# Attention worked in units of two tiles, with the values as the stationary operand

## The chip, the cores and the metric

The kernel runs on one core of a Trainium2 chip. The metric is the time of one execution on the device, in microseconds. Before the change it is 1089.62 us, the median of three runs (1089.47 to 1090.13).

## What is computed

Three stages follow each other: attention whose weights below a threshold are set to zero, a mixture of experts that sends each token to the best of 8, and a gated feed-forward. The change touches the first.

```python
# q, k, v: (4, 8, 576, 64)
scores = scale * np.matmul(q, k.transpose(0, 1, 3, 2))
thresh = np.max(scores, axis=-1, keepdims=True) - tau
scores = np.where(scores >= thresh, scores, -1000000000.0)
scores = scores - np.max(scores, axis=-1, keepdims=True)
attn = np.exp(scores)
attn = attn / (np.sum(attn, axis=-1, keepdims=True) + 1e-09)
return np.matmul(attn, v).astype(np.float32)
...
xn = x / (np.linalg.norm(x, axis=-1, keepdims=True) + 1e-06)
en = expert_emb / (np.linalg.norm(expert_emb, axis=-1, keepdims=True) + 1e-06)
logits = xn @ en.T / tau
expert_idx = np.argmax(logits, axis=1)
```

## The kernel before

Each engine runs its own instruction stream, in order, and the streams meet at semaphores. The code of `attention` (L154) writes all five streams out. The 32 heads are taken as 16 pairs (two sequences, the same head). A pair has 9 tiles of 128 queries against 576 keys: four of each sequence, and one "tail" tile with the last 64 queries of both. That makes 144 tiles, one after another.

A tile passes through these steps.

1. `scores_tile` (PE, L336, the product at L359): the queries, with their high and low parts on the two halves of the partitions, are stationary, and 288 key columns move at a time, once for `kt_hi` and once for `kt_lo`. That is 4 products in fp32r for a tile and 8 for a tail tile. They go to one of three score buffers of two PSUM banks each.
2. `max_tile` (DVE, L604): the row maximum (L607), then the threshold (L610).
3. `exp_tile` (ACT, L472, L476): the exponential with the maximum as bias.
4. `mask_tile` (DVE, L613, L618): what lies under the threshold becomes zero.
5. `probs_t` (PE, L364, L369): five products with the identity turn the 128x576 probabilities round, back into the tile's score buffer.
6. `transposed_out` (ACT, L479, L483): a copy of 640 columns to `prob_t`.
7. `values` (PE, L380, L401): the turned probabilities (128x128) are stationary, and 74 columns move: 64 of the values, 2 of ones, which give the row sum, and 8 of the product of values and expert embeddings, which give the token's logits. There are 5 chunks of keys, and each f32 product is two instructions in the trace, so 10 for a tile. A tail tile moves both sequences' columns, 148.
8. `values_out` (ACT, L492, L503): a copy to `o_sb`.

Once in a pair `own_values` (L372, L376) multiplies the next pair's values with the embeddings: 5 f32 products, 10 instructions, that move 16 columns each. `keys_hi` and `keys_scaled` (ACT, L529 and L534) and `split` (POOL, L816) prepare the next pair's keys and queries, `normalise` (POOL, L838) divides the finished pair by its sums, and `sums_inv` (DVE, L627) makes the reciprocals.

PE's order is written by hand in one loop: for tile g it issues `values(g - 2)`, `scores_tile(g + 2)`, `probs_t(g)`. ACT's is `transposed_out(g)`, `exp_tile(g + 2)`, `values_out(g - 1)`, and DVE's `max_tile(g + 1)`, `mask_tile(g)`. Beside the second half of the pairs DVE also takes the routing steps of the first half of the tokens (`early_routing`, L672). After the last tile DVE goes on with the routing of the rest (L1772), while PE has the first products of the experts (`hidden_products`, L1350) to fill the time.

Of the kernel before, what the change touches and what calls it, by code (L numbers as in the profile page):

```python
# [104 lines left out]
STEPS = PAIRS * TILES  # L105
HALF = SEQ // 2
Q_COLS = 2 * MAIN + 2 * 128
KEY_CHUNKS = 5
V_COLS = D + 2 + EXPERTS
OWN = slice(D + 2, D + 2 + EXPERTS)  # L110
SPARE = 2 * V_COLS + 2 * EXPERTS * KEY_CHUNKS
VE_AT = 3
KEYS_AT = 2
HI_AT = (4, 6)
SQUARES_AT = ((9, 0), (9, 8), (10, 0), (10, 5), (10, 7), (11, 0), (11, 8), (12, 0), (12, 7))
EARLY = 11 * TILES
RANKS_AT = EARLY + 4
TOKENS_AT = EARLY + 2 * TILES + 4
ROWS_AT_TILES = (EARLY + 3 * TILES + 4, EARLY + 3 * TILES + 5)
LAST = STEPS - TILES  # L120
NEXT_AT = (PAIRS - 3, PAIRS - 2)
# [6 lines left out]
def tile_at(g):  # L128

    p, t = g // TILES, g % TILES  # L130
    return t if p < PAIRS - 1 else (t + TILES - 1) % TILES


FUSED = 6
# [16 lines left out]
FILLERS = (3, 6, 3)  # L151


def attention(nc, block, sem, q, k, v, vt, emb, emb_t, w1, w2, x_rows, weights, ident, consts, early, token_of, xt, logit,  # L154
              squares, s_xrows):

# [7 lines left out]
    with ExitStack() as ctx:  # L164
# [13 lines left out]
        v_in = sb_above("v_in", [128, 3, KEY_CHUNKS, 2, V_COLS])  # L178
        qt = sb_above("qt", [128, 2, Q_COLS], F32R)
        emb_sq = sb_above("emb_sq", [128, FEAT])  # L180
# [11 lines left out]
        expo = sb("expo", [128, 3, SEQ])  # L192
        vt_in = sb_hole("vt_in", [128, KEY_CHUNKS * 128])
        prob_t = sb("prob_t", [128, 3, KEY_CHUNKS * 128])
        o_sb = sb("o_sb", [128, 2, TILES, V_COLS])
# [3 lines left out]
        own = sb_hole("own", [128, TILES, EXPERTS])  # L199
        share = sb_hole("share", [128, TILES, EXPERTS])  # L200
        es = sb("es", [EXPERTS, 4])
        neg_max = sb("neg_max", [128, TILES])
        thresh = sb("thresh", [128, TILES])
# [19 lines left out]
        s_half_q, s_half = sem("s_half_q"), sem("s_half")  # L223
# [4 lines left out]
        s_q = [sem(f"s_q{i}") for i in range(2)]  # L228
# [26 lines left out]
        def own_ps(p):  # L255

            g = TILES * (p - 1) + VE_AT
            return o_ps[g % 2][:, 2 * V_COLS:2 * V_COLS + KEY_CHUNKS * 2 * EXPERTS].rearrange("p (c n) -> p c n", c=KEY_CHUNKS)
# [1735 lines left out]
```

## Time and profile before

| | before |
|---|---|
| median of 3 runs | 1089.62 us |
| the profiled execution | 1089.68 us |
| span of the profile | 1088.0 us |
| PE busy, share of the span | 99% |
| PE weight load busy | 92% |
| DVE, ACT, POOL busy | 50%, 46%, 22% |
| granted TensorE clock | 1.000 |

The span runs from the first to the last instruction; 1.7 us of the execution lie around it. Matmuls are pipelined, so their lengths overlap: the time that one costs is the distance from its start to the next start, not its length.

### The profile page before, as it was taken

How to read it: one execution, taken by the hardware profiler on the slowest of the kernel's cores; microseconds unless marked ns; L12 is line 12 of the kernel's file. 1: busy time of each engine (PE TensorE's matmuls, PEld its weight loads, DVE VectorE, ACT ScalarE, POOL GpSimd, SP SyncE). 2: the span in 40 equal slices, each digit the busy share in tenths (PEclk: the TensorE clock that was granted, in tenths of full speed). 3: DMA queues.
4: the chain of work that ended last, by engine and by line, in shares of the span. 5: the costliest groups of instructions: out<-in, count | busy, mean ns of one | idle time of the engine just before them, and what ended most of it. 6: DMA issues, size and time to landing. Idle time of an engine off the chain costs nothing.

```text
span 1088.0 us, 19248 instructions
## 1 busy us (share of the span) xinstructions
PE 1077.7 (99%) x6773; PEld 998.0 (92%) x6774; DVE 548.3 (50%) x958; ACT 500.3 (46%) x882; POOL 237.0 (22%) x221
## 2 busy tenths in 40 slices
PE   9999999999999999999999999999999999999998
PEld 8999999999999788888888899999999999999997
DVE  6777677767777783555543544322322223223222
ACT  7678777877776663553452442221211212212212
POOL 6433653464332222221211100010100100100101
PEclk9999999999999999999999999999999999999999
DMA  7323324253302266665633322010010100100000
GB/s 248 129 87 112 116 87 164 73 190 140 126 23 66 71 241 215 203 203 193 220 117 121 119 93 68 1 59 1 22 38 1 58 0 0 58 0 1 30 1 29
DMA packets 36986, 101.26 MB, mean 93 GB/s; under 512 B 3049, under 2 KB 5737, under 8 KB 36913
## 3 DMA queue, kind: packets, MB, share of 16 engines
q1 hardware_dynamic: 30848, 78.95, 21.1%
q0 software_dynamic: 5904, 21.26, 5.8%
q8 instruction: 46, 0.75, 0.3%
q14 instruction: 28, 0.22, 0.1%
q10 hardware_dynamic: 160, 0.08, 0.0%
HBM read 85.32 MB, written 14.95 MB: 92 GB/s over the span
## 4 chain that ended last, share of the span: by engine, by line
PE 95%; DVE 2%; issue 1%; ACT 1%; ACTq 1%; DMA 0%; POOL 0%; DVEq 0%; POOLq 0%
PE o_ps L401 14%; PE hb L1402 14%; PE hp L1350 10%; PE yp L1372 10%; PE hp L1420 9%; PE scores L359 8%; PE scores L369 7%; PE gp L1402 7%; PE vp L1402 7%; PE xb L1420 5%; PE o_ps L376 2%; PE hb L1365 1%; PE xb L1338 1%; PE yp L1387 1%; DVE neg_max L607 0%
## 5 line engine op out<-in xcount | busy, mean ns | idle before, releaser
L401 PE MATMUL o_ps<-v_in,prob_t 128*128 128x74 f32 (+1 forms) x1440 | 181.0, 273 | 0.2 <-ACT prob_t L483 0.2
L401 PEld LDWEIGHTS o_ps<-v_in,prob_t 128*128 128x128 f32 x1440 | 173.9, 192 | 0.3 <-ACT prob_t L483 0.3
L607 DVE TENSOR_REDUCE neg_max<-scores 128x1 f32<-128x576 f32 x144 | 109.1, 757 | 85.8 <-PE scores L359 84.7
L483 ACT ACTIVATE prob_t<-scores 128x640 f32<-128x640 f32 x144 | 102.0, 709 | 74.9 <-PE scores L369 74.4
L618 DVE SCALAR_TENSOR_TENSOR expo<-scores,thresh,expo 128x576 f32<-128x576 f32 x144 | 116.4, 808 | 0.5 <-DVE thresh L610 0.5
L476 ACT ACTIVATE expo<-scores,neg_max 128x576 f32<-128x576 f32 x144 | 107.4, 746 | 0.4 <-DVE neg_max L607 0.4
L1325 POOL DMA_INDIRECT out<-stage,out_row x18 | 17.7, 986 | 397.8 <-ACT stage L1618 394.4
L369 PE MATMUL scores<-ident,expo 128*128 128x128 f32 x720 | 102.2, 273 | 0.9 <-DVE expo L618 0.9
L359 PE MATMUL scores<-kt_hi,qt 128*128 128x288 f32 x320 | 101.6, 334 | 0.7 <-ACT prob_t L483 0.4
L1402 PE MATMUL hb<-f_xt_hi,w_hi 128*128 128x384 f32 x288 | 97.4, 338 | 0.0
L1402 PE MATMUL hb<-f_xt_hi,w_lo 128*128 128x384 f32 x288 | 96.6, 335 | 0.0
L1402 PE MATMUL hb<-f_xt_lo,w_hi 128*128 128x384 f32 x288 | 96.5, 335 | 0.0
L359 PE MATMUL scores<-kt_lo,qt 128*128 128x288 f32 x320 | 89.1, 295 | 0.0
L1737 DVE TENSOR_TENSOR act_in<-gp,sig 128x384 f32<-128x384 f32 x36 | 20.1, 558 | 134.4 <-ACT sig L1605 134.4
L369 PEld LDWEIGHTS scores<-ident,expo 128*128 128x128 f32 x720 | 85.7, 140 | 2.0 <-DVE expo L618 1.9
L1737 DVE TENSOR_TENSOR act_in<-hb,sig 128x384 f32<-128x384 f32 x36 | 20.1, 558 | 127.4 <-ACT sig L1605 127.4
L1605 ACT ACTIVATE sig<-gp 128x384 f32<-128x384 f32 x36 | 17.7, 492 | 135.4 <-PE vp L1402 135.4
L1605 ACT ACTIVATE sig<-hb 128x384 f32<-128x384 f32 x36 | 17.7, 492 | 127.5 <-PE hb L1402 127.5
L835 POOL TENSOR_TENSOR kt_lo<-k_raw,kt_hi 128x1152 fp32r<-128x1152 f32 x15 | 39.6, 2642 | 159.6 <-ACT k_raw L534 159.6
L1609 ACT ACTIVATE st_hi<-s 128x384 fp32r<-128x384 f32 x70 | 36.7, 525 | 79.0 <-DVE s L1739 79.0
L1372 PE MATMUL yp<-w_hi,ht_hi 128*128 (+1 forms) x168 | 67.5, 402 | 0.5 <-DVE ht_lo L1720 0.5
L1372 PE MATMUL yp<-w_hi,ht_lo 128*128 (+1 forms) x168 | 65.8, 392 | 0.0
(322 smaller groups left out, 2423.1 us busy)
## 6 DMA issues: line engine op xcount, KB each, us to landing
stage<-in_moe_w SPq DMA_DIRECT2D x18, 1024.0 KB, 6.0
stage_more<-in_moe_w SPq DMA_DIRECT2D x14, 1024.0 KB, 8.4
q_raw<-in_q SPq DMA_DIRECT2D x15, 640.0 KB, 7.1
k_raw<-in_k SPq DMA_DIRECT2D x15, 576.0 KB, 6.2
v_in<-in_v SPq DMA_DIRECT2D x16, 370.0 KB, 3.0
ys<-y_out POOLq DMA_DIRECT2D x21, 256.5 KB, 3.3
vt_in<-in_vt SPq DMA_DIRECT2D x16, 320.0 KB, 2.9
stage<-in_moe_w_val SPq DMA_DIRECT2D x3, 1024.0 KB, 5.3
```

The source lines that it names most:

```text
L359: last = nc.tensor.matmul(scores[g % 3][:, half, 0:HALF], qt[:, par, c:c + 128], kt[:, par, keys], start=(m == 0 and kt is kt_hi), stop=(m ...
L369: last = nc.tensor.transpose(dst[:, 128 * c:128 * (c + 1)], expo[:, g % 3, key:key + 128], ident[:])
L401: last = nc.tensor.matmul(dst, prob_t[:, g % 3, 128 * c:128 * (c + 1)], src, start=(c == 0), stop=(c == KEY_CHUNKS - 1))
L476: nc.scalar.activation(expo[:, g % 3, :].rearrange("p (a c) -> p a c", a=2), scores[g % 3][:, :, 0:HALF], ACT.Exp, bias=neg_max[:, g % TIL ...
L483: nc.scalar.activation(prob_t[:, g % 3, :], scores[g % 3][:].rearrange("p a c -> p (a c)")[:, 0:KEY_CHUNKS * 128], ACT.Copy).then_inc(s_pt ...
L607: V.tensor_reduce(neg_max[:, t:t + 1], scores[g % 3][:, :, 0:HALF], mybir.AxisListType.XY, ALU.max, negate=True).then_inc(s_max, 1)
L618: V.scalar_tensor_tensor(probs, scores[g % 3][:, :, 0:HALF], thresh[:, t:t + 1], probs, ALU.is_ge, ALU.mult).then_inc(s_prob, 1)
L1350: last = nc.tensor.matmul(hp[:, half, :], xt[a][:, 128 * k:128 * (k + 1)], w[b][:, off:off + 512], start=(k == 0 and a + b == 0), stop=(k ...
L1372: last = nc.tensor.matmul(yp[:], ht[a][:, 128 * k:128 * (k + 1)], w[b][:, FEAT * k:FEAT * (k + 1)], start=(k == 0 and a + b == 0), stop=(k ...
L1402: last = nc.tensor.matmul(dst[:, 0:GT], w[a][:, 3 * (f // 4) + which, k, 128 * (f % 4):128 * (f % 4 + 1)], f_xt[buf][b][:, k, :], start=(n ...
L1420: last = nc.tensor.matmul(op[t], gated[a][:, 128 * t:128 * (t + 1)], w[b][:, 3 * (f // 4) + 2, f % 4, :], start=(f == 0 and n == 0), stop= ...
L1737: nc.vector.tensor_tensor(act_in[:], gp[f % 2][:, 0:GT], sig[:], ALU.mult).then_inc(s_prod, 1)
```

## The change

Attention goes in 72 units of two tiles instead of 144 tiles. Two pairs make a "couple" of 9 units: four units of the first pair's full tiles, one unit of the second pair's, then the unit with both pairs' tail tiles, then three more of the second pair.

- Buffers: two score buffers of four PSUM banks, each for a unit, in place of three of two banks and two output buffers. Tile 0 lies in columns 0 to 575 of the buffer and tile 1 in 1472 to 2047, so that both outputs of the turn fit, and the outputs of other units use the free part of the second bank.
- Scores: a tile's keys move as 512 and 64 columns, not 288 twice.
- Turn: 4 products for the first tile and 5 for the second, 9 for a unit in place of 10.
- Values: the values (128 keys x 64 features) are stationary and the turned probabilities move, 128 columns. The first tile's output goes to PSUM partitions 0 to 63, the second tile's to 64 to 127. The output is then features x tokens. `outputs_out` (ACT) copies it to `o_t`, and `turn_back` (PE) multiplies it with `back`, a matrix of the identity and the embeddings, which gives 2 x 72 columns with tokens on the partitions again, logits included. `turned_out` (ACT) copies those to `o_sb`. For a unit of tails the products take 64 columns each, and the turn back is four products.
- Row sums come from the mask's own accumulator (`accum_out`) on DVE.
- `own_values`, `own_out` and the `vt` input are gone; `v` has no columns of ones or logits.
- The keys are scaled on POOL (`scale_keys`), in halves, and ACT makes `kt_hi` alone, in halves.
- `early_routing` has the same steps in fewer places; the first rows are turned in four parts instead of two.
- At the end PE takes `values` of the last unit and the last two `turn_back` between the first products of the experts.

The core of the diff:

```diff
+def unit_tiles(u):
+    first, w = 2 * (u // PER_COUPLE), u % PER_COUPLE
+    if w < 4:
+        return [(first, 2 * w), (first, 2 * w + 1)]
+    if w == TAILS_AT:
+        return [(first, 8), (first + 1, 8)]
+    i = max(w - 5, 0)
+    return [(first + 1, 2 * i), (first + 1, 2 * i + 1)]
...
+        expo = sb("expo", [128, 2, 2 * SEQ])
+        prob_t = sb("prob_t", [128, 2, P_COLS])
...
-        scores = [ctx.enter_context(nc.psum_tensor(f"scores{i}", [128, 2, PSUM_BANK], F32)) for i in range(3)]
-        o_ps = [ctx.enter_context(nc.psum_tensor(f"o_ps{i}", [128, PSUM_BANK], F32)) for i in range(2)]
-        s_const = sem("s_const")
+        scores = [ctx.enter_context(nc.psum_tensor(f"scores{i}", [128, 4 * PSUM_BANK], F32)) for i in range(2)]
...
+        def made_ps(u):
+            host, at = (u + 1, PSUM_BANK) if u < UNITS - 1 else (u, SECOND_MAIN)
+            return scores[host % 2][:, at:at + 128]
+        def back_ps(u, n=2 * O_COLS):
+            host, at = {UNITS - 2: (UNITS - 1, 2 * PSUM_BANK), UNITS - 1: (UNITS - 1, SECOND_MAIN)}.get(u, (u + 2, PSUM_BANK))
+            return scores[host % 2][:, at + 128:at + 128 + n]
...
+            if w != TAILS_AT:
+                for c in range(KEY_CHUNKS):
+                    for slot, (p, t) in enumerate(tiles):
+                        at, chunk = probs_of(slot, c)
+                        last = nc.tensor.matmul(made_ps(u)[D * slot:D * (slot + 1), :], v_in[:, p % 2, chunk, t // 4, :],
+                                                prob_t[:, u % 2, at:at + 128], start=(c == 0), stop=(c == KEY_CHUNKS - 1))
+            else:
+                for slot, (p, t) in enumerate(tiles):
+                    for c in range(KEY_CHUNKS):
+                        for side in range(2):
+                            at, chunk = probs_of(slot, c)
+                            at += TAIL * side
+                            last = nc.tensor.matmul(made_ps(u)[D * side:D * (side + 1), TAIL * slot:TAIL * (slot + 1)],
+                                                    v_in[:, p % 2, chunk, side, :], prob_t[:, u % 2, at:at + TAIL],
+                                                    start=(c == 0), stop=(c == KEY_CHUNKS - 1))
+            last.then_inc(s_o, 1)
...
+            pe.wait_ge(s_o_t, u + 1)
+            if w != TAILS_AT:
+                last = nc.tensor.matmul(back_ps(u), o_t[:, u % 2, :],
+                                        back[:, tiles[0][0] % 2, :, :].rearrange("p s d -> p (s d)"), start=True, stop=True)
+            else:
+                for slot in range(2):
+                    for side in range(2):
+                        last = nc.tensor.matmul(back_ps(u)[:, O_COLS * slot:O_COLS * (slot + 1)], tails_t[:, slot, :],
+                                                back[:, slot, side, :], start=(side == 0), stop=(side == 1))
...
+                if u >= 2:
+                    pe.wait_ge(s_pt_sb, 2 * (u - 2) + 2)
...
+            def unit_scores(u):
+                scores_tile(2 * u, ((0, MAIN),))
+                scores_tile(2 * u + 1, ((MAIN, SEQ), (0, MAIN)))
+                if u == 2:
+                    pe.wait_ge(s_emb_2, 1)
+                elif u >= 3:
+                    pe.wait_ge(s_o_t, u - 2)
+                if u >= 4:
+                    pe.wait_ge(s_o_sb, u - 3)
+                scores_tile(2 * u, ((MAIN, SEQ),)).then_inc(s_scores, 1)
...
+                first, to = (0, 0) if slot == 0 else (MAIN, SECOND_MAIN - 128)
+                for c in range(4 if slot == 0 else KEY_CHUNKS):
+                    last = nc.tensor.transpose(scores[u % 2][:, to + 128 * c:to + 128 * (c + 1)],
+                                               expo[:, u % 2, first + 128 * c:first + 128 * (c + 1)], ident[:])
...
+            scores_tile(0, ((0, HALF), (HALF, MAIN), (MAIN, SEQ)))
+            embeddings_scale()
+            scores_tile(1, ((MAIN, SEQ), (0, MAIN))).then_inc(s_scores, 1)
+            keep_warm(FILLERS[2], scores[1][:, 0:PSUM_BANK], qt[:, 0, :])
+            unit_scores(1)
+            for u in range(UNITS):
+                probs_t(2 * u)
+                if u == UNITS - 1:
+                    turn_back(pe, u - 2)
+                probs_t(2 * u + 1)
+                if u >= 1:
+                    values(pe, u - 1)
+                if 2 <= u < UNITS - 1:
+                    turn_back(pe, u - 2)
+                if u + 2 < UNITS:
+                    unit_scores(u + 2)
...
+            def outputs_out(u):
+                act.wait_ge(s_o, u + 1)
+                if 1 <= u < UNITS - 1:
+                    act.wait_ge(s_turned, u)
+                if u % PER_COUPLE != TAILS_AT:
+                    last = nc.scalar.activation(o_t[:, u % 2, :], made_ps(u), ACT.Copy)
                 else:
+                    if u == TAILS_AT:
+                        act.wait_ge(s_tails, 1)
                     for side in range(2):
-                        rows = slice(TAIL * side, TAIL * (side + 1))
-                        last = nc.scalar.activation(o_sb[rows, p % 2, row_tile(t), :],
-                                                    o_ps[g % 2][rows, V_COLS * side:V_COLS * (side + 1)], ACT.Copy)
+                        rows = slice(D * side, D * (side + 1))
+                        last = nc.scalar.activation(tails_t[rows, :, TAIL * side:TAIL * (side + 1)],
+                                                    made_ps(u)[rows, :].rearrange("p (a t) -> p a t", a=2), ACT.Copy)
+                last.then_inc(s_o_t, 1)
...
+                        dst = o_sb[p % 2][:, row_tile(t):row_tile(t) + 2, :].rearrange("p t d -> p (t d)")
+                        last = nc.scalar.activation(dst, back_ps(u), ACT.Copy)
...
+            for u in range(UNITS):
+                transposed_out(2 * u)
+                if u + 1 < UNITS:
+                    exp_tile(2 * u + 2)
+                transposed_out(2 * u + 1)
+                if u + 1 < UNITS:
+                    exp_tile(2 * u + 3)
+                if u >= 1:
+                    outputs_out(u - 1)
+                if u >= 2:
+                    turned_out(u - 2)
+                for p in range(1, PAIRS):
+                    if u in keys_hi_at(p):
+                        keys_hi(p, keys_hi_at(p).index(u))
...
+                V.scalar_tensor_tensor(probs, tile_scores(scores, g), thresh[:, g % 4:g % 4 + 1], probs, ALU.is_ge, ALU.mult,
+                                       accum_out=sums[:, p % 2, row_tile(t):row_tile(t) + 1]).then_inc(s_prob, 1)
...
+            for u in range(UNITS):
+                max_tile(2 * u)
+                max_tile(2 * u + 1)
+                thresholds(u)
+                mask_tile(2 * u)
+                mask_tile(2 * u + 1)
+                if u == 0:
+                    embeddings_scaled()
+                for p in range(PAIRS - 1):
+                    if u == last_unit(p) + 1:
+                        sums_inv(p)
+                if u >= LAST_PAIR_FROM:
+                    last_sums_inv(u)
...
+            def scale_keys(p, half):
+                keys = slice(SEQ * half, SEQ * (half + 1))
+                pool.wait_ge(s_k[2 * (p % 2) + half], half_loaded(p, half))
+                nc.gpsimd.tensor_scalar(k_raw[:, p % 2, keys], k_raw[:, p % 2, keys], k_scale[:], None,
+                                        ALU.mult).then_inc(s_k_scaled, 1)
...
+            for j in range(COUPLES):
+                for p in range(2 * j + 2, min(2 * j + 4, PAIRS)):
+                    scale_keys(p, 0)
+                    scale_keys(p, 1)
+                    split(p, 0)
+                    split(p, 1)
+                    if p == FIRST_ROWS_AT:
+                        first_rows()
...
+            attended.values(pe, UNITS - 1)
+            hidden_products(w_in, range(0, 1), range(0, 1))
+            attended.turn_back(pe, UNITS - 2)
+            attended.turn_back(pe, UNITS - 1)
+            hidden_products(w_in, range(1, KC), range(0, 1)).then_inc(s_h0, 1)
```

## Rows read from the trace of the kernel before

**Rows 1.** The page, its part 1: busy time, share of the span, instructions.
```profile
PE 1077.7 (99%) x6773; PEld 998.0 (92%) x6774; DVE 548.3 (50%) x958; ACT 500.3 (46%) x882; POOL 237.0 (22%) x221
```
**Rows 2.** The page, part 4: shares of the chain that ended last.
```profile
PE 95%; DVE 2%; issue 1%; ACT 1%; ACTq 1%; DMA 0%; POOL 0%; DVEq 0%; POOLq 0%
```
**Rows 3.** Busy time by stretch; third column on: each engine's busy us, then PEclk.
```profile
6.10:360.30 354.20, 352.37 (x2990) 348.29 (x2988) 259.06 (x519) 266.00 (x525) 156.06 (x116) 1.00 0.34 117
150.00:300.00 150.00, 149.91 (x1279) 148.73 (x1277) 109.56 (x213) 115.75 (x235) 73.25 (x44) 1.00 0.38 129
```
**Rows 4.** Groups by form, 150 to 300 us: busy us, mean ns, idle before.
```profile
L401 PE MATMUL o_ps<-v_in,prob_t 128*128 128x74 f32 x544 | 67.3, 270 | 0.0
L369 PE MATMUL scores<-ident,expo 128*128 128x128 f32 x310 | 43.9, 272 | 0.0
L401 PE MATMUL o_ps<-v_in,prob_t 128*128 128x148 f32 x70 | 10.0, 289 | 0.0
```
**Rows 5.** Timeline of PE in mid-attention: start us, length us, work.
```profile
292.94 1.24 PE L401 MATMUL o_ps<-v_in,prob_t 128*128 128x74 f32 x10
293.97 0.38 PE L359 MATMUL scores<-kt_hi,qt 128*128 128x288 f32 x1
294.19 0.30 PE L359 MATMUL scores<-kt_lo,qt 128*128 128x288 f32 x1
294.32 0.30 PE L359 MATMUL scores<-kt_hi,qt 128*128 128x288 f32 x1
294.59 0.71 PE L369 MATMUL scores<-ident,expo 128*128 128x128 f32 x5
295.14 1.42 PE L401 MATMUL o_ps<-v_in,prob_t 128*128 128x148 f32 x10
296.30 0.39 PE L359 MATMUL scores<-kt_hi,qt 128*128 128x288 f32 x1
```
**Rows 6.** Timeline of PE around the product of values and embeddings.
```profile
305.38 1.23 PE L376 MATMUL o_ps<-emb,vt_in 128*128 128x16 f32 x10
306.46 0.38 PE L359 MATMUL scores<-kt_hi,qt 128*128 128x288 f32 x1
```
**Rows 7.** Timeline of PE: the last values, then products of 512 columns.
```profile
359.16 1.34 PE L401 MATMUL o_ps<-v_in,prob_t 128*128 128x74 f32 x10 [0.15 <-ACT prob_t L483]
360.61 0.39 PE L1350 MATMUL hp<-w_lo,xt_hi 128*128 128x512 f32 x1
360.84 0.40 PE L1350 MATMUL hp<-w_hi,xt_lo 128*128 128x512 f32 x1
```
**Rows 8.** Timeline of DVE and ACT beside Rows 5, then the routing's first step.
```profile
293.38 0.21 DVE L610 TENSOR_SCALAR thresh<-neg_max,tau_abs 128x1 f32<-128x1 f32 x1
293.51 0.81 DVE L618 SCALAR_TENSOR_TENSOR expo<-scores,thresh,expo 128x576 f32<-128x576 f32 x1
293.14 0.70 ACT L483 ACTIVATE prob_t<-scores 128x640 f32<-128x640 f32 x1
293.74 0.73 ACT L476 ACTIVATE expo<-scores,neg_max 128x576 f32<-128x576 f32 x1
294.36 0.23 ACT L503 ACTIVATE o_sb<-o_ps 128x74 f32<-128x74 f32 x1
361.26 0.23 DVE L1772 TENSOR_REDUCE best<-logit 128x9 f32<-128x72 f32 x1
```
**Rows 9.** Groups of DVE and ACT, 12 to 360 us (page's columns).
```profile
L607 DVE TENSOR_REDUCE neg_max<-scores 128x1 f32<-128x576 f32 x141 | 106.8, 758 | 85.8 <-PE scores L359 84.7
L529 ACT ACTIVATE kt_hi<-k_raw,k_scale 128x1152 fp32r<-128x1152 f32 x15 | 19.0, 1266 | 0.0
```
**Rows 10.** Groups of POOL, 12 to 360 us (page's columns).
```profile
L826 POOL TENSOR_TENSOR qt<-q_raw,qt 64x1280 fp32r<-64x1280 f32 x15 | 44.1, 2940 | 1.2
L824 POOL CAST qt<-q_raw 128x1280 fp32r<-128x1280 f32 x15 | 18.8, 1253 | 6.2 <-PE scores L359 4.1 <-DMA q_raw<-in_q 2.0
```
**Rows 11.** Timeline of PE at the start: the first turned probabilities.
```profile
10.16 0.76 PE L369 MATMUL scores<-ident,expo 128*128 128x128 f32 x5 [0.59 <-DVE expo L618]
```

More of the change, by code:

```diff
@@ new lines, in early_ranks @@
+        def early_ranks(pe):
+            pe.wait_ge(s_early, 6)
+            ranks = spare_ps(RANKS_AT, TILES * EXPERTS).rearrange("p (t e) -> p t e", e=EXPERTS)
+            last = nc.tensor.matmul(ranks, consts.below_b[:], early.onehot_b[:, 0:TILES, 1:PARTS], start=True, stop=False)
+            for d in range(1, TILES):
+                last = nc.tensor.matmul(ranks[:, d:TILES, :], consts.ones_b[:], early.onehot_b[:, 0:TILES - d, 1:PARTS],
+                                        start=False, stop=(d == TILES - 1))
+            return last
@@ new lines, in early_tokens, with early_rows_t @@
+        def early_tokens(pe):
+            pe.wait_ge(s_early, 19)
+            for t in range(TILES):
+                last = nc.tensor.matmul(spare_ps(TOKENS_AT, 2), early.row_b[:, t, :], early.pre_token_b[:, t, :],
+                                        start=(t == 0), stop=(t == TILES - 1))
+            return last
+        def early_rows_t(pe, u):
+            pe.wait_ge(s_pre, 16)
+            n = ROWS_AT_UNITS.index(u)
+            return nc.tensor.transpose(spare_ps(u, 128), early.x_pre[:, 128 * n:128 * (n + 1)], ident[:])
@@ L356, in scores_tile @@
                     for m, (c, key) in enumerate(todo):
[L357 removed]
                         for kt in (kt_hi, kt_lo):
[L359 removed]
+                            last = nc.tensor.matmul(score_cols(u, slot, key0, key1), qt[:, par, c:c + 128],
+                                                    kt[:, par, key + key0:key + key1],
@@ L537, in weights_hi, with keys_hi @@
+            def keys_hi(p, half):
+                keys = slice(SEQ * half, SEQ * (half + 1))
+                act.wait_ge(s_k_scaled, 2 * (p - 1) + half + 1)
+                if p >= 2:
+                    act.wait_ge(s_scores, last_unit(p - 2) + 1)
+                nc.scalar.activation(kt_hi[:, p % 2, keys], k_raw[:, p % 2, keys], ACT.Copy).then_inc(s_k_hi, 1)
             def weights_hi(c, half):
@@ new lines, in last_logits @@
+            def last_logits():
+                u = UNITS - 1
+                dve.wait_ge(s_o_sb, u + 1)
+                dve.wait_ge(s_last_inv, 2 * (u - LAST_PAIR_FROM) + 2)
+                dve.wait_ge(s_logit, logit_parts(PAIRS - 2))
+                for tile in range(*last_tiles(u).indices(TILES)):
+                    last = V.scalar_tensor_tensor(logit[:, TILES + tile, :], o_sb[1][:, tile, D:O_COLS], row_inv[:, 1, tile:tile + 1],
+                                                  logit[:, TILES + tile, :], ALU.mult, ALU.add)
+                last.then_inc(s_logits, 1)
@@ L880, in _ @@
-            normalise(PAIRS - 2)
-        return Attended(s_x, s_o_sb, s_logits, s_last_inv, s_xt_hi, s_xt_lo, s_sq)
+            pool.wait_ge(s_tau_done, 3)
+            scale_keys(1, 0)
+            for par in range(2):
+                nc.gpsimd.tensor_copy(back[:, par, :, 0:D], ident[:].rearrange("p (s d) -> p s d", s=2))
+            pool.wait_ge(s_emb_2, 1)
+            turning_back(0)
+            turning_back(1)
+            nc.gpsimd.tensor_copy(qt[:, 0, tails], q_raw[:, 0, tails]).then_inc(s_first_rest, 1)
@@ L885 @@
+            for u in range(LAST_PAIR_FROM, UNITS):
+                normalise_unit(u)
+        return Attended(s_x, s_o_sb, s_logit, s_logits, s_xt_hi, s_xt_lo, s_sq, values, turn_back)
 @dataclass
@@ L895 @@
     squares: object
+    values: object
+    turn_back: object
 BEHIND_ROWS = 480
```

714 lines of the change are left out of this document (316 added, 398 removed).

## The prediction

> **What bounds the kernel now.** I read the page's first part first: PE is busy for 99% of the span at DVE 50%, ACT 46% and POOL 22% [rows 1], and the chain that ended last is 95% PE [rows 2]. Then the stretches: from the first scores (6.1 us) to the end of the last values (360.3 us) PE is busy for 352.4 of 354.2 us, in mid-attention for 149.9 of 150, at the full granted clock, while DVE has 73% and ACT 77% [rows 3]. So attention costs what PE's queue costs, and a busy share says nothing of whether a product is a dear one. For that I go to the timeline and take the distance between starts.
>
> The turn, 128 columns in f32: (0.71 - 0.27) / 4 = 0.109 us each [rows 4, 5]. Values with 148 columns moving: (1.42 - 0.289) / 9 = 0.126 us, with 74 columns (1.24 - 0.270) / 9 = 0.108, and with 16 columns 1.08 / 10 = 0.108 [rows 4 to 6]. So a product never comes cheaper than 0.108 us, the load of 128 stationary columns, and above that an f32 stream costs 0.126 / 148 = 0.85 ns a column. The 74 columns would need 0.063 us alone: 1.03 us of a tile's 2.20 is mostly load. In fp32r, 288 columns cost 0.13 and 512 cost 0.23 [rows 5, 7].
>
> **The sum before.** A tile is 295.14 - 292.94 = 2.20 us: values 1.03, scores 0.62, turn 0.55 [rows 5]. A tail tile has 1.16 in place of 1.03 and four more products of 0.134: 0.67 more. `own_values` is 1.08 [rows 6]. Two pairs: 18 x 2.20 + 2 x 0.67 + 2 x 1.08 = 43.1 us, times 8 = 345 of the 354 us; the rest is the fill and the routing's small products, which stay.
>
> **The change, PE's work in a unit of two full tiles.**
> - Turn: 9 x 0.109 = 0.98 (before 1.10).
> - Scores: 4 products of 512 columns at 0.23, and 4 of 64. The trace has no fp32r product so narrow. Its stream alone, scaled from the 288, would be 0.03, its load 0.108; the load is paid by every product I see, also by the one of 16 columns, so I take 0.108: 0.92 + 0.43 = 1.35 (before 8 x 0.134 = 1.07). This part is a loss of 0.28.
> - Values: 20 instructions (5 chunks, 2 tiles, 2 each), 128 columns moving: 0.109 of stream each, and a load of only 64 columns, 0.054. The trace has no product on half of the columns. Below: if the halves stream at the same time, 10 x 0.109 = 1.09. Queue order allows that: the second pass of one half can run beside the first of the other. Above: one after another, 20 x 0.109 = 2.18, and with a load that does not hide 20 x 0.163 = 3.3. I take 1.10, since the outputs, the stationary columns and the loads of the two halves are disjoint and the four loads of a chunk (0.22) just fit under its two streams (0.22). Before it was 2 x 1.03.
> - Turn back: 2 passes of 144 columns at 0.85 ns: 0.25, new.
> - Going from f32 to fp32r: the first distance is 0.22 instead of 0.13, 0.04 of it won back ahead [rows 5]: 0.05, once in a unit.
> - Going into the halves and out of them: not in the trace. Below: nothing. Above: the array runs empty, 0.272 - 0.109 = 0.163, and the next load cannot go ahead, 0.108: 0.27. The nearest row is the change of type above, 0.05 to 0.09; I take 0.10, twice: 0.20.
>
> Sum: 0.98 + 1.35 + 1.10 + 0.25 + 0.05 + 0.20 = 3.93 against 4.40.
>
> The unit of tails: its 40 value instructions move 64 columns (0.054) and load 64 (0.054), the loads one after another: 2.2. Scores are double, 2.70. The turn back is 8 instructions at the load's 0.108, 0.86. Over a plain unit it costs 1.1 + 1.35 + 0.61 = 3.06 more.
>
> A couple: 9 x 3.93 + 3.06 = 38.4 against 43.1, or 4.7 us, times 8 = 37 us.
>
> **Does PE still set the pace?** What loops over the engines now: exponential of tile 1 (0.73), 0.05 to DVE, its mask (0.81), the accumulator's read, the next unit's first maximum (0.76), its exponential (0.62 to the next start), the copy of the turned tile 1 (0.60), and the exponential again [rows 8, 9]. The accumulator's read isn't in the trace: between nothing and 0.21, the length of the one-column threshold; I take 0.13, the distance from that to the mask. The loop is 3.7 us, 0.2 under PE's 3.93. The scores of unit u + 2 wait for the copy of unit u's second turn; behind that turn PE has values and turn back, 1.35 us and more, against 0.16 of drain, 0.70 of copy and 0.05: just hidden. The last 64-column product waits also for both output copies of ACT; it stands 1.1 us later still, so these have until then. Queued behind these waits on PE is the whole next unit. ACT's own work in a unit is four large instructions (0.5 to 0.62 each) and two copies near 0.25, 2.9 us, and 0.63 (half of 1.27, [rows 9]) in the four units of nine with `keys_hi`: under 3.6. DVE has 2 x 0.76 + 2 x 0.81 + 0.13 + 0.26 = 3.5. POOL gets the scaling: 1152 columns between 1.13 (the cast's rate) and 2.65 us (the subtraction's) a pair [rows 10], so 18 to 42 us on its 156 us, in about 320: it hides, at nothing. On SP's queue `vt` is gone and the values of a pair now stand behind the next pair's keys and queries, whose wait is for a split some four units before the values are due (16 us); that hides too, and costs what it is late by if POOL falls behind. Each of these is hidden by PE's 3.93 alone; if PE's unit falls below 3.7, the loop is late next.
>
> **Start and end.** At the start the whole first unit must be scored before its first maximum, and the second turn waits behind the first; the turn at 10.16 us [rows 11] comes some 0.7 later, and the first two units run at the loop's latency: +2 us. At the end the last two units have no scores to fill PE: 2.3 us of work in a loop of 3.5, 2.4 us idle, where before the last three tiles lose about 1.5: +1. From the last mask to the start of the routing (361.26, [rows 8]) copy, turn back and copy come in, +1.2 us, but PE has `hidden_products` (0.23 each) until then: nothing. So 37 - 3 = 34 us. The profiled execution took 1089.68 us, the median 1089.62, so the span's 1088.0 with 1.7 around it stands for both: 1089.7 - 34 = **1056 us**.
>
> **Two rules of the Trainium skill.** It says (TensorE: Matmul & The Clock Gate, Part 3, "What overlaps and what doesn't") that a weight load overlaps a running matmul only where the row group differs. The trace disagrees: 148 columns cost 0.126 us, not 0.126 + 0.108, and all use every row. By the rule the value products would be the 3.3 us above, and the time is that of rival 4. It also says (TensorEngine Tiling (Array Packing), Key Properties) that changing the tiling mode drains the engine. No row here shows a change of mode; by that rule the two changes cost the upper price, and the time is that of rival 2.
>
> **The rivals.**
> 1. Leaving and entering the halves costs nothing: 0.20 less, times 72 = 14 us; the loop (3.7) then holds it from going lower: 1042 us. For it: the turn and the values follow each other in [rows 5] without a gap. Chance 0.12.
> 2. Both changes empty the array: 0.54 in place of 0.20, times 72 = +24 us: 1080 us. A longer loop (0.3 more from waits and a dear accumulator read would give 4.0, +7 us) goes in the same direction. Chance 0.16.
> 3. The halves don't run together, so the change makes PE's work dearer: values at 2.18, +1.08 in 64 units = +69, 1125, or 1111 if then the changes of arrangement are free; 1118 us. It decides against the change from 1.10 + 34 / 64 = 1.63 us of values a unit. For it: the trace has never two products streaming at once; every distance in [rows 5] is one full stream or load. Chance 0.17.
> 4. As 3, and loads don't hide in the halves: 3.3 - 1.1 = 2.2 us in 64 units, +141 us: 1197 us. Against it the 0.126 us. Chance 0.02.
> 5. Gains and losses cancel within 0.2% (2.2 us, about what a measurement of this kernel can tell from no change): 0.01.
>
> **How the numbers follow.** The forecast, 1045 to 1068 us, has 0.52. The range that leaves out no more than 2 in 10 takes in rival 1 to 1038 and rival 2 whole, and leaves out 3 and 4: 1038 to 1090. Faster: 0.52 + 0.12 + 0.16 less a little at the edge, and so 0.79; same 0.01; slower 0.20.
>
> **What would show it.** In the profile after: value instructions of the two halves starting in pairs, a chunk's four in 0.22 us (against 0.44); the distance from the last turn to the first values, and from the last values to the turn back, 0.2 and not 0.38 or more; the 64-column scores at 0.108; units 3.9 us apart, tails 7.0 in all; idle time of PE in attention under 3%, with the loop's waits on ACT's `prob_t` copy the first to appear; the expert and feed-forward stages as before. A distance above 0.16 between value products of different halves makes the prediction wrong at once.

## The result, and the profile after

The changed kernel takes 1086.17 us (median of 7 runs, 1081.61 to 1087.11) against 1090.1 for the kernel before (7 runs, 1089.47 to 1092.13): a ratio of 0.9958, with a 95% interval of 0.9942 to 0.9973. That is faster by 3.9 us, where 34 were forecast. The profiled execution took 1086.33 us, with a span of 1084.3. The page's part 1 and the shares of the chain that ended last, to be held against [rows 1, 2]:

```profile
PE 1054.4 (97%) x6895; PEld 932.6 (86%) x6896; DVE 576.3 (53%) x1008; ACT 476.8 (44%) x874; POOL 302.4 (28%) x337
```
```profile
PE 90%; DVE 6%; issue 2%; ACT 1%; DVEq 0%; DMA 0%; ACTq 0%; POOL 0%; POOLq 0%
```

PE works 23 us less (1077.7 to 1054.4), though part of that work now runs at half the clock, and its share falls from 99 to 97%; DVE's share of the chain goes from 2 to 6%. PE now waits for something. The stretches of mid-attention say how much (columns as in [rows 3]):

```profile
100.00:150.00 50.00, 46.97 (x448) 40.81 (x445) 41.76 (x78) 34.59 (x72) 31.82 (x30) 0.93 0.39 130
150.00:200.00 50.00, 46.36 (x432) 40.15 (x430) 42.56 (x72) 33.26 (x71) 34.73 (x30) 0.93 0.21 71
```

Before, PE was busy for 149.91 of 150 us at a granted clock of 1.00 [rows 3]; now it stands still for 3.0 and 3.6 us in 50, at 0.93. The waits of PE from 12 to 340 us (total us, times, longest us) name whom it waits for:

```profile
PE scores L507 <- DVE expo L702: 14.1, 5, 3.0
PE scores L478 <- ACT prob_t L562: 6.8, 7, 2.1
```

The first line is four waits of 3.03 us and one of 2.0 us at the start: the turn waits for DVE's mask. I had named ACT's copy `prob_t` as the first wait to appear; it is there, but second. A normal unit and one of the four, in the timeline of PE (start us, length us, work):

```profile
187.18 1.20 PE L507 MATMUL scores<-ident,expo 128*128 128x128 f32 x9
188.31 1.31 PE L394 MATMUL scores<-prob_t,v_in 128*64 128x128 f32 x20
189.55 0.51 PE L416 MATMUL scores<-back,o_t 128*128 128x144 f32 x2
189.84 0.47 PE L478 MATMUL scores<-kt_hi,qt 128*128 128x512 f32 x1
...
191.19 0.55 PE L507 MATMUL scores<-ident,expo 128*128 128x128 f32 x3
...
202.42 2.18 PE L507 MATMUL scores<-ident,expo 128*128 128x128 f32 x9 [3.03 <-DVE expo L702]
204.54 2.40 PE L394 MATMUL scores<-prob_t,v_in 128*64 128x128 f32 x20
206.87 0.85 PE L416 MATMUL scores<-back,o_t 128*128 128x144 f32 x2
```

The unit from 187.18 to 191.19 is 4.01 us. The one at 202.42 begins after 3.03 us of standing still, and its turn and values then take nearly twice as long (2.18 for 1.20, 2.40 for 1.31). The stretches around it (columns as above) show why:

```profile
199.80:201.50 1.70, 0.00 (x0) 0.00 (x0) 1.64 (x1) 0.00 (x0) 1.70 (x2) 1.00 1.00 258
201.54:208.37 6.83, 5.95 (x34) 5.08 (x35) 4.92 (x11) 2.91 (x6) 3.28 (x2) 0.50 0.98 341
208.40:215.00 6.60, 6.60 (x58) 5.82 (x57) 4.10 (x8) 3.37 (x7) 2.49 (x3) 1.00 0.02 5
```

PE is at 2.4 GHz, stands still from 199.4 us on, and is granted 1.2 GHz for the 6.83 us from 201.54 on. What DVE and POOL did meanwhile (their timelines, DVE's first):

```profile
195.40 1.42 DVE L686 TENSOR_REDUCE neg_max<-scores 128x1 f32<-128x576 f32 x2 [0.20 <-PE scores L478]
196.86 4.57 DVE L692 TENSOR_SCALAR thresh<-neg_max,tau_abs 128x2 f32<-128x2 f32 x1
201.54 0.82 DVE L702 SCALAR_TENSOR_TENSOR expo<-scores,thresh,expo 128x576 f32<-128x576 f32 x1
```
```profile
196.72 0.20 POOL L924 COPY back<-emb 128x16 f32<-128x16 f32 x1
196.87 4.54 POOL L929 TENSOR_TENSOR w_lo<-stage,w_hi 128x2048 fp32r<-128x2048 f32 x1
```

The threshold, a sum over two numbers in each partition, takes 4.57 us, and ends when POOL's subtraction of 2048 columns ends (196.87 + 4.54 = 201.41, 196.86 + 4.57 = 201.43). In all four places its start stands 0.01 us ahead of POOL's, and it waits all the same. DVE counts as busy all the while: the wait stands inside the duration of the instruction, and no view lists it as idle time. Whoever reads shares alone sees DVE at 53% and no cause. The group (busy us, mean ns), after and before; before, each of the 144 took 212 to 215 ns, also the eight that begin and end inside one of POOL's four subtractions of 2048 columns:

```profile
L692 DVE TENSOR_SCALAR thresh<-neg_max,tau_abs 128x2 f32<-128x2 f32 x72 | 56.8, 789 | 2.5
```
```profile
L610 DVE TENSOR_SCALAR thresh<-neg_max,tau_abs 128x1 f32<-128x1 f32 x144 | 30.8, 214 | 5.1
```

Of the 72 thresholds 48 take over 0.24 us. 41 of them end 0.02 to 0.03 us after an instruction of POOL (subtractions and casts for the most part). The other seven stand beside POOL's scaling of the keys (1.72 us each, two in a row) and end 0.96 to 0.97 us before the instruction under way does, as here, DVE first:

```profile
175.93 0.67 DVE L692 TENSOR_SCALAR thresh<-neg_max,tau_abs 128x2 f32<-128x2 f32 x1
```
```profile
175.84 3.43 POOL L884 TENSOR_SCALAR k_raw<-k_raw,k_scale 128x576 f32<-128x576 f32 x2
```

The 4.57 us come four times, in units 12, 21, 30 and 39, at the same place of each couple. From start to start, such a unit and the one ahead of it take 7.22 + 7.96 to 8.14 us, in place of the 4.02 + 5.40 of the kernel with one column below: 23.5 us over the four.

### The profile page after: what moved, and what is told of

Its sections match the earlier page's. It is cut to its first block, busy times and chain, and to the rows that moved or that the text cites. A ratio compares the mean times of both kernels' runs of the same rounds, so it can differ in the third digit from the quotient of the medians.

```text
span 1084.3 us, 19692 instructions
## 1 busy us (share of the span) xinstructions
PE 1054.4 (97%) x6895; PEld 932.6 (86%) x6896; DVE 576.3 (53%) x1008; ACT 476.8 (44%) x874; POOL 302.4 (28%) x337
## 4 chain that ended last, share of the span: by engine, by line
PE 90%; DVE 6%; issue 2%; ACT 1%; DVEq 0%; DMA 0%; ACTq 0%; POOL 0%; POOLq 0%
PE hb L1537 14%; PE hp L1485 10%; PE yp L1507 10%; PE hp L1555 9%; PE scores L478 9%; PE gp L1537 7%; PE vp L1537 7%; PE scores L394 6%; PE scores L507 6%; PE xb L1555 5%; PE scores L416 2%; DVE thresh L692 2%; PE hb L1500 1%; DVE neg_max L686 1%; PE xb L1473 1%
## 5 line engine op out<-in xcount | busy, mean ns | idle before, releaser
L562 ACT ACTIVATE prob_t<-scores 128x512 f32<-128x512 f32 (+1 forms) x144 | 93.7, 651 | 84.5 <-PE scores L507 84.3
L686 DVE TENSOR_REDUCE neg_max<-scores 128x1 f32<-128x576 f32 x144 | 101.7, 748 | 34.7 <-PE scores L478 33.9
L478 PE MATMUL scores<-kt_hi,qt 128*128 128x64 f32 (+2 forms) x321 | 106.0, 345 | 6.8 <-ACT prob_t L562 6.8
L507 PE MATMUL scores<-ident,expo 128*128 128x128 f32 x648 | 93.2, 292 | 14.2 <-DVE expo L702 14.1
L478 PE MATMUL scores<-kt_lo,qt 128*128 128x64 f32 (+2 forms) x321 | 90.4, 339 | 0.0
L394 PE MATMUL scores<-prob_t,v_in 128*64 128x128 f32 x1280 | 88.4, 287 | 0.0
L507 PEld LDWEIGHTS scores<-ident,expo 128*128 128x128 f32 x648 | 74.5, 148 | 15.4 <-DVE expo L702 15.3
L394 PEld LDWEIGHTS scores<-prob_t,v_in 128*64 128x64 f32 x1280 | 72.5, 143 | 11.6 <-issue 10.3
L478 PEld LDWEIGHTS scores<-kt_hi,qt 128*128 128x128 f32 x321 | 62.5, 195 | 19.8 <-issue 5.9
L478 PEld LDWEIGHTS scores<-kt_lo,qt 128*128 128x128 f32 x321 | 62.3, 194 | 6.7
```

What stands on the lines that cost most here:

```text
L394: last = nc.tensor.matmul(made_ps(u)[D * slot:D * (slot + 1), :], v_in[:, p % 2, chunk, t // 4, :], prob_t[:, u % 2, at:at + 128], start=( ...
L478: last = nc.tensor.matmul(score_cols(u, slot, key0, key1), qt[:, par, c:c + 128], kt[:, par, key + key0:key + key1], start=(m == 0 and kt ...
L507: last = nc.tensor.transpose(scores[u % 2][:, to + 128 * c:to + 128 * (c + 1)], expo[:, u % 2, first + 128 * c:first + 128 * (c + 1)], ide ...
L562: nc.scalar.activation(prob_t[:, u % 2, dst], scores[u % 2][:, src], ACT.Copy).then_inc(s_pt_sb, 1)
L686: V.tensor_reduce(neg_max[:, g % 4:g % 4 + 1], tile_scores(scores, g), AX, ALU.max, negate=True).then_inc(s_max, 1)
```

## The experiments

**One column at a time.** The theory: with two numbers in a partition the threshold can't run beside a POOL instruction, with one it can, as in the kernel before. The rival: the units are late for another reason, of PE's own new products, and the long threshold is only where DVE waits anyway. The edit to the changed kernel:

```
-                two = slice(2 * (u % 2), 2 * (u % 2) + 2)
-                V.tensor_scalar(thresh[:, two], neg_max[:, two], -1.0, tau_abs[:], ALU.mult, ALU.subtract).then_inc(s_thr, 1)
+                for slot in range(2):
+                    one = slice(2 * (u % 2) + slot, 2 * (u % 2) + slot + 1)
+                    last = V.tensor_scalar(thresh[:, one], neg_max[:, one], -1.0, tau_abs[:], ALU.mult, ALU.subtract)
+                last.then_inc(s_thr, 1)
```

> The changed kernel with the threshold of a unit made as two instructions of one column each instead of one of two columns; nothing else. Theory A: the two-column threshold (SBUF to SBUF, f32) can't run beside a POOL instruction and waits for its end. In the profile of the changed kernel it took 4.57 us four times, each time ending with POOL's subtraction for w_lo, and 0.23 us where POOL was idle; the excess over 0.2 us sums to 42 us. One column was never longer than 0.22 us in the kernel before. By A every threshold takes 0.21 us, units 12, 21, 30 and 39 (with the one before each) lose 5.8 us each, 23 us, the other stalls and the start some 7 more, the granted clock is 1.00 after the start, and the time is 1050 to 1060 us. Theory B: PE waits because the next pair's keys and queries come late from POOL, which now also scales the keys: nothing changes, 1084 to 1088 us. Theory C: the clock falls because the products on half of the columns keep the array less busy: the stalls go, the half clock stays in mid-attention, 1065 to 1075 us.

Measured: 1058.92 us (4 runs, 1056.57 to 1062.4), ratio to before 0.9708 (0.968 to 0.9737). One more instruction in each unit makes the kernel 27 us faster. The same stretches as above, and the thresholds from 12 to 325 us:

```profile
100.00:150.00 50.00, 50.00 (x496) 43.66 (x496) 39.77 (x98) 38.62 (x79) 41.12 (x34) 1.00 0.35 118
150.00:200.00 50.00, 50.00 (x516) 43.41 (x512) 40.77 (x102) 38.60 (x85) 39.39 (x33) 1.00 0.37 125
```
```profile
L693 DVE TENSOR_SCALAR thresh<-neg_max,tau_abs 128x1 f32<-128x1 f32 x142 | 23.8, 209 | 2.5
```

In these stretches PE is never idle and at the full clock. Of the three theories put on record only A has this time: by B (POOL late) nothing was to change, by C (the halves keep the array less busy) the clock was to stay halved. The routing's first step, `best<-logit`, starts at 332.36 us, against 357.62 in the changed kernel and 361.26 before [rows 8]. From there to the end of the span it is 727.1, 726.7 and 726.7 us: nothing changed behind attention. Of the 25.3 us between the two, 23.5 are the four places.

**POOL's long instruction in pieces.** If POOL's running instruction sets the wait, a shorter one ends it sooner, and the threshold may keep its two columns.

```
-                nc.gpsimd.tensor_tensor(weights.ring[1][:, 0, c, :], weights.stage[:, c % 2, :],
-                                        weights.ring[0][:, 0, c, :].bitcast(F32), ALU.subtract).then_inc(weights.lo, 1)
+                for n in range(8):
+                    cols = slice(CHUNK // 8 * n, CHUNK // 8 * (n + 1))
+                    last = nc.gpsimd.tensor_tensor(weights.ring[1][:, 0, c, cols], weights.stage[:, c % 2, cols],
+                                                   weights.ring[0][:, 0, c, cols].bitcast(F32), ALU.subtract)
+                last.then_inc(weights.lo, 1)
```

> The changed kernel, thresholds of two columns kept, with POOL's four subtractions for w_lo (2048 columns, 4.55 us each) each cut into eight of 256 columns (0.6 us each). Theory A (a two-column threshold waits for the end of the POOL instruction that runs): the four waits of 4.57 us become at most 0.6 us, 23 us go, 1060 to 1065 us; should POOL keep the way closed over its whole row of back-to-back instructions, nothing changes, 1086. Theory B (POOL comes late with the next pair): a little slower, as eight instructions cost POOL more than one, 1086 to 1090 us.

Measured: 1062.34 us (1061.12 to 1063.61), ratio 0.9747 (0.9731 to 0.9763). The thresholds:

```profile
L692 DVE TENSOR_SCALAR thresh<-neg_max,tau_abs 128x2 f32<-128x2 f32 x72 | 37.2, 517 | 2.5
```

The mean falls from 789 to 517 ns and the longest from 4.58 to 1.70 us. The thresholds that wait up to 1.7 us beside POOL's other work still do, and cost little (the median is 3.4 us over that of one column, and the intervals of the two overlap): what counts is not the sum of the waits but the few that are longer than what PE has queued.

**The kernel before with two columns.** If this is the cause, the old kernel must suffer as well, without anything of the new arrangement. Its threshold gets a second column that nobody reads, and `neg_max` and `thresh` twice the columns (and `neg_max` is set to zero once, at the start).

```
-                V.tensor_scalar(thresh[:, t:t + 1], neg_max[:, t:t + 1], -1.0, tau_abs[:],
+                V.tensor_scalar(thresh[:, 2 * t:2 * t + 2], neg_max[:, 2 * t:2 * t + 2], -1.0, tau_abs[:],
```

> The kernel before, with its threshold made over two adjacent columns instead of one (the second column is a constant nobody reads); nothing else. Theory A: its 144 thresholds now wait for POOL too, up to 4.57 us beside w_lo and 2.9 us beside the subtraction of the queries' low part; with DVE idle only 0.47 us in a tile the waits come through to PE: 1100 to 1130 us, with the granted clock under 1.00 in places. Theories B and C: 1089 to 1091 us, the added column costs 0.01 us.

Measured: 1127.56 us (1126.81 to 1130.13), ratio 1.0349 (1.0332 to 1.0366): 37 us for a column that nobody reads. DVE and POOL, and then the stretch from 100 to 300 us:

```profile
171.62 3.40 DVE L610 TENSOR_SCALAR thresh<-neg_max,tau_abs 128x2 f32<-128x2 f32 x1
```
```profile
170.46 4.54 POOL L859 TENSOR_TENSOR w_lo<-stage,w_hi 128x2048 fp32r<-128x2048 f32 x1
```
```profile
100.00:300.00 200.00, 186.69 (x1453) 182.32 (x1454) 151.34 (x233) 132.82 (x260) 81.94 (x49) 0.92 0.30 98
```

Here the threshold comes when POOL's instruction is 1.16 us old, and waits for the rest of it: 171.62 + 3.40 = 175.02, 170.46 + 4.54 = 175.00. PE is busy for 186.69 us at a clock of 0.92 (before: idle for 0.09 of 150 us, at 1.00).

**Two columns apart.** Are two adjacent numbers (8 bytes) the trigger, or any two? The columns of the two tiles are put two apart, so that the threshold reads and writes columns `u % 2` and `u % 2 + 2`.

```
+def col(g):
+    return g // 2 % 2 + 2 * (g % 2)
...
-                two = slice(2 * (u % 2), 2 * (u % 2) + 2)
+                two = slice(u % 2, u % 2 + 3, 2)
```

> The changed kernel with its one threshold instruction for two tiles, but the two columns lie 8 bytes apart instead of next to each other (also in the row maximum). This asks what of the two columns makes the instruction wait for POOL. If it is that there is more than one element, the time is that of the changed kernel, 1084 to 1088 us, with thresholds of 4.57 us beside w_lo. If it is that the two are adjacent, the thresholds take 0.21 to 0.24 us and the time is that of e1_one_column, 1056 to 1062 us, or a little under, since an instruction a unit is saved.

Measured: 1085.41 us (3 runs, 1084.19 to 1086.36), ratio 0.9955 (0.9939 to 0.9971), and the group is as it was:

```profile
L696 DVE TENSOR_SCALAR thresh<-neg_max,tau_abs 128x2 f32<-128x2 f32 x72 | 56.9, 790 | 2.5
```

It is the number of elements, and not whether they are adjacent.

**One half after the other.** This is for the largest term of the sum, the 1.10 us of the values, and for rival 3. On top of the one-column threshold all ten products of the first half come ahead of all ten of the second.

```
-                for c in range(KEY_CHUNKS):
-                    for slot, (p, t) in enumerate(tiles):
+                for slot, (p, t) in enumerate(tiles):
+                    for c in range(KEY_CHUNKS):
```

> As e1_one_column, with the value products of a unit in another order: all ten instructions of the first tile (column half 0 to 63), then all ten of the second (64 to 127), so that no two neighbours but one pair lie in different halves. If the gain of the halves comes from products that stream at the same time, a unit's values go from 1.10 to 2.18 us, +1.08 in 64 units, 69 us over e1_one_column, 1115 to 1130 us. If the halves are cheap only because their load is half as long (0.054 us under a stream of 0.109), nothing changes.

Measured: 1099.7 us (2 runs, 1098.28 and 1101.13), ratio 1.0086 (1.0066 to 1.0106). A unit of the one-column kernel, and then one of this kernel, in PE's timelines:

```profile
169.12 1.20 PE L507 MATMUL scores<-ident,expo 128*128 128x128 f32 x9
170.26 1.31 PE L394 MATMUL scores<-prob_t,v_in 128*64 128x128 f32 x20
171.50 0.51 PE L416 MATMUL scores<-back,o_t 128*128 128x144 f32 x2
...
173.14 0.33 PE L507 MATMUL scores<-ident,expo 128*128 128x128 f32 x1
```
```profile
188.65 1.21 PE L507 MATMUL scores<-ident,expo 128*128 128x128 f32 x9
189.78 2.02 PE L394 MATMUL scores<-prob_t,v_in 128*64 128x128 f32 x20
191.73 0.51 PE L416 MATMUL scores<-back,o_t 128*128 128x144 f32 x2
...
193.38 0.33 PE L507 MATMUL scores<-ident,expo 128*128 128x128 f32 x1
```

I had expected 1115 to 1130 us. The values take 191.73 - 189.78 = 1.95 us in place of 171.50 - 170.26 = 1.24. So the halves do stream at the same time, and only by turns fully: this order alone makes the kernel slower than the one before. It isn't the full 20 x 0.109 = 2.18 that I expected. By the start times of the single products the second half's first one starts at 190.497 us, when the first half's seventh (190.491) has only just started: some four of the first half's products still run beside it. How far ahead the second half may start, and why no further, stays open.

**Routing's early steps spread.** With the threshold mended, one long wait of PE is left. In the one-column kernel, PE and then DVE:

```profile
251.79 0.47 PE L478 MATMUL scores<-kt_hi,qt 128*128 128x512 f32 x1 [2.09 <-ACT prob_t L562]
```
```profile
247.53 1.00 DVE L787 TENSOR_SCALAR e_q<-e_rank 128x9 f32<-128x9 f32 x1
...
249.53 1.41 DVE L686 TENSOR_REDUCE neg_max<-scores 128x1 f32<-128x576 f32 x2
```

The timeline names ACT's copy, but the copy is late because the maxima ahead of it are: DVE does eight small instructions in a row (246.7 to 249.5 us) in front of them, two of which belong to every pair and six to the routing. One of the six meets POOL in the same way as the threshold did (nine numbers, 1.00 us, until POOL's subtraction `kt_lo` ends). The steps are handed out over units 51 to 56, in the order in which they depend on each other:

```
-                elif u == EARLY + 8:
+                elif u == EARLY + 5:
                     dve.wait_ge(s_spare, 1)
                     V.tensor_tensor(early.place[:], early.place[:], own_e, ALU.mult).then_inc(s_early, 1)
+                elif u == EARLY + 6:
...
+                elif u == EARLY + 7:
...
+                elif u == EARLY + 8:
                     rows_of(0, 11)
                 elif u == EARLY + 9:
                     rows_of(1, 12)
+                elif u == EARLY + 10:
```

> e1_one_column with the early routing's steps of unit 54 (eight DVE instructions in a row, 2.5 us between a mask and the next maximum) spread over units 51 to 56. In e1_one_column PE waits 2.1 us for the copy of the turned tile in unit 54 and the clock is halved for the 3.4 us after it. If those come from DVE's row of routing steps, units 54 and 55 go from 6.4 and 5.5 us to near 4.3 each: 3 to 4 us less, 1054 to 1056 us. If they come from POOL, which gathers rows and falls behind there, nothing changes, 1058 to 1060 us.

Measured: 1056.43 us (4 runs, 1054.9 to 1058.34), ratio 0.9697 (0.9681 to 0.9713). Units 54 and 55 take 4.29 and 4.01 us in place of 6.41 and 5.53, as forecast, and the routing starts at 325.94 us in place of 332.36. Of these 6.4 us the two units are 3.6; another 2.7 are the first two units, at the full clock in this execution. By the medians the gain is 2.5 us, and the intervals of the two kernels overlap: it is read from the units.

**PE kept busy at the start.** In the profiled execution of the one-column kernel the granted clock is half from 14.1 to 20.9 us, in the first two units, between which PE stands idle. Seven products into a part of PSUM not yet in use fill one of these gaps, on top of the last kernel.

```
+                if u == 0:
+                    pe.wait_ge(s_emb_2, 1)
+                    keep_busy(7)
```

> e6_spread with seven products of 384 columns that nobody reads behind the turn of unit 0, where PE waits 1.6 us for ACT's copy. In e1_one_column the clock is halved from 14.1 to 20.9 us, in e2_pool_pieces, with the same wait, it wasn't. If the wait decides, the clock stays at 1.00 at the start in every run, units 0 and 1 take 4.4 and 4.0 us and the time is 2 to 3 us under e6_spread, with less spread among runs; if the start is bound by the load of the keys or by the loop over DVE and ACT alone, it is the same within 0.5 us.

Measured: 1055.5 us (4 runs, 1054.78 to 1057.67), ratio 0.9689 (0.9673 to 0.9705). That is 0.9 us less, not 2 to 3. The intervals of the last two overlap, and the profiled execution of the kernel without the products is at the full clock in attention anyway: whether they bring anything isn't told apart. Both beat the two kernels of this case, by 34 to 35 us the one before.

## Why the prediction was right and wrong

**The step that failed** is in "Does PE still set the pace?": the threshold, which stands in DVE's sum at 0.13 us (0.21 long before) and not at all in the loop, and POOL's work put down as "it hides, at nothing". Both were taken as independent of each other, because in the trace of before they are: none of its 144 thresholds is longer than 215 ns, though the same subtractions of 2048 columns run there. But the threshold changed its shape from one column to two, and I priced the instruction that it replaces, not the one that it became. No row of before has DVE and POOL in conflict. The missing terms are four waits, 23.5 us of the 30 by which the forecast was missed, with a price in two parts. In each, PE stands still for 3.03 us; the other half is the clock, at 1.2 GHz for 6.83 us from the end of each standstill on (in the one shown, from 0.9 us before it).

The price could have been bounded. If a threshold falls at any time and waits for what POOL is doing, its mean wait is the sum of (length squared / 2) over POOL's instructions, divided by the stretch. With POOL's groups of the changed kernel from 12 to 340 us (30 x 1.73, 30 x 1.55, 30 x 1.41, 30 x 0.72, 14 x 1.17 and 4 x 4.54 us) that is 169 / 328 = 0.51 us; measured is 0.79 - 0.23 = 0.56. The groups of before, which were there to be read, give nearly the same (15 x 2.94, 15 x 2.64, 15 x 1.25, 14 x 1.16 and 4 x 4.56 us): 180 / 328 = 0.55. The last of them, from 12 to 340 us, is not among the rows that the prediction shows:

```profile
L858 POOL TENSOR_TENSOR w_lo<-stage,w_hi 128x2048 fp32r<-128x2048 f32 x4 | 18.2, 4557 | 0.0
```

DVE's own work, which I put at 3.5 us, would be 4.0 with half a microsecond more, over PE's 3.93: a rival that had to be told. The mean wait alone isn't what came, though: most units with a wait of half a microsecond still take 4.02 us. The four long instructions are longer than all slack.

The Trainium skill says what lies behind it (SBUF — State Buffer, "🔬 SBUF: two separate sides", "Who interferes with whom"): DVE and GpSimd share one pair of SBUF ports as an exclusive lock, and a `tensor_scalar` in a mode that uses both ports blocks against a GpSimd instruction for the whole of it. Its page VectorE: DVE Perf Modes, "Mode 2×_2P", gives the condition: both operands in SBUF, and an outermost dimension of more than one element that can be halved or is equally odd on both sides. The traces agree with the condition: one element never waits (0.21 us), two do (up to 4.57), nine do (1.00), and the maxima, whose input is in PSUM, stay at 0.75 us. "For the whole of it" they show in 41 of the 48 waits; beside the scaling of the keys the way is free 0.96 us before POOL's instruction ends. That the ports are the cause is the page's account: the runs show who waits, for how long and for which shapes.

**The rest of the sum** can be read where nothing disturbs it, in the one-column kernel. Distances between starts, from the single products of the unit at 169.12 us, with the forecast in brackets:

- Halves at the same time: the two products of a pair start 6 ns apart, pairs follow each other at 0.109 us (the second at 0.16), and it is 1.04 us from the first start to the last, or 1.15 with the last stream (1.10).
- Entering the halves 0.203 - 0.109 = 0.09 us, leaving them 0.202 - 0.109 = 0.09 (0.10 each; 0 and 0.27 were the ends).
- From the turn back to the first scores 0.29 us (0.25, and 0.05 for the change of type, part of which falls in the scores below).
- Scores 1.36 us (1.35), but by two errors that cancel: the products of 64 columns take 0.03 and 0.11 (0.108 each), while each `kt_hi` and `kt_lo` product of 512 in a pair takes 0.31 and 0.23 (0.23 each). The first 0.31 of a unit stands behind the change of type, as the 0.22 for 0.13 in [rows 5], the second behind a narrow product. That this second one pays for the load that the narrow product hid is argued, not shown.
- The first of the nine turns takes 0.17 in place of 0.11 us, which I had not counted.
- The unit, in distances from the first turn: 0.93 to the last turn, 0.20 to the first value, 1.04 to the last, 0.20 to the turn back, 0.29 to the scores, 1.36 to the next turn: 4.02 us (3.93).
- The tails of a couple cost 2.26 us more than plain units (3.06). Their scores and their turn back came out as forecast; their 40 value products take 1.32 us and not 2.2, since loads and streams of the two halves run beside each other here too (a pair in 0.058 us).
- A couple is 92.3 to 130.7 us = 38.4 (38.4). That it fits so well is chance: nine times 0.09 too little and once 0.80 too much.

So PE's part of the sum held, and the one-column kernel ends at 1058.92 us, 3 above the forecast of 1056. What the profiled execution shows beyond the forecast is the start (first turn at 11.7 us, then a stretch at half clock) and units 54 and 55. With the routing spread the kernel is at 1056.43, and with the products at the start at 1055.5; what the start is worth isn't told apart.

**The rivals.** Rival 3 (halves one after another) fell in the changed kernel by the 6 ns, and is nearly what the order of the other kernel gives. Rival 4 fell with it. Rival 2's price (0.27) for a change of arrangement is refuted by 0.09, though its time, 1080, is nearer to the result than the forecast. That the result lies inside the range of 1038 to 1090 is luck: the range reaches that far for rival 2 alone. Rival 5 (no change within 2.2 us) came nearer still, by gains and losses that cancel, and it named none of those that did. It was to be "a longer loop (0.3 more...)" at most; what came was not a longer loop but four single waits of 3 us. Rival 1 fell by the same 0.09.

**POOL.** It was to do the scaling between 1.13 and 2.65 us a pair; it takes 2 x 1.73 = 3.45, above both ends. For its own queue this hides, as forecast. What I did not see is that each instruction of POOL is a time in which DVE can be held.

**What was to show it.** The pairs, the change at 0.2 and the stages behind attention came as written. The products of 64 columns did not, and tails and units each missed in opposite directions. The idle time of PE under 3% did not hold (3.0 and 3.6 us in 50, 6 and 7%), nor did the name of the first wait.

## What to carry to other kernels

When an edit changes the shape of a small instruction, price the new shape, and look at what runs beside it: on DVE a `tensor_scalar` of two or more f32 numbers a partition, from SBUF to SBUF, can last as long as the POOL instruction that it meets, so either give DVE one column at a time or cut POOL's long instructions; here each of the two brought 24 to 27 us. An instruction that is sometimes many times its shortest duration is a wait that no idle time shows; compare the shortest with the mean in each group. And ask of a standstill of PE whether it costs twice, once for itself and once for the clock behind it, as the four of 3.03 us did.

## What the runs showed of the hardware

- A DVE `TENSOR_SCALAR` of 128x2, SBUF to SBUF in f32, lasts 0.23 us alone and up to 4.57 beside a POOL subtraction of 128x2048; it ends 0.02 to 0.03 us after POOL's instruction. Beside POOL's `TENSOR_SCALAR` of 128x576 it can end 0.96 us before it. With 128x1 it is 0.20 to 0.22 us always. Eight bytes apart or adjacent makes no difference (mean 790 and 789 ns).
- A standstill of PE of 3.03 us behind a full load halves the granted clock for 6.83 us, one of 2.09 us for 3.41 us in the one-column kernel and one of 2.1 us for 6.83 us in the kernel with POOL's pieces; one of 1.84 us (in the changed kernel, at 314 us) left it at full.
- Products on the two column halves (64 stationary columns each) stream at the same time when they come by turns: 20 of them, two passes each of 10, take 1.24 us with the change out of the halves, against 1.95 us when one half's ten come first.
- Going between the full array and halves costs 0.09 us each way.
- The accumulator's read behind a mask is an instruction of its own of 83 ns; the timeline gives it nearly the same start as the instruction behind it (the second mask of a unit at 177.46, the read at 177.45 us), so it adds nothing that can be seen to the loop.
